# Sorting and routing tokens batch by batch in an attention, expert and dense-layer kernel

## Chip, cores and metric

The kernel runs on one core of one Trainium2 chip. The metric is the device time of one execution in microseconds, the median over runs.

## The reference

Three layers follow one another. Their inputs are drawn at random; `k`, `q`, `v` are 2 batches x 8 heads x 768 tokens x 64.

```python
# 1 linear attention with decay, in blocks of 64 tokens
intra = (q_b k_b^T * Dmask) v_b          # Dmask = lam^(i-j) for i >= j
inter = (q_b * lam_pow) kv_state
out[b] = intra + inter
kv_state = lam^64 * kv_state + (k_b * rev_pow)^T v_b
# 2 mixture of experts, on x = the attention's rows, 1536 x 512, E = 8, F = 1024
logits = x @ w_gate + modality_bias[modality_id]     # modality_id is 0 or 1
e_idx = argmax(logits); gate_w = softmax(logits)[e_idx]
out[mask_e] = gate_w * (relu(x[mask_e] @ w1[e]) @ w2[e])
# 3 dense layer, 512 -> 2048 -> 512
h = x @ w_in; out = (h * clip(h + 3, 0, 6) / 6) @ w_out
```

Everything is float32. Because the rows of the attention are small beside the modality bias, a token's expert is in practice set by its modality.

## The kernel before

Each product in float32 is made of three passes over rounded halves: `hi*hi`, `hi*lo`, `lo*hi`. ScalarE (ACT) makes the `_hi` part of every operand by a copy, VectorE (DVE) makes the `_lo` part as the difference, and TensorE (PE) multiplies. GpSimd (POOL) makes the decayed queries and issues gathers and scatters; SyncE (SP) issues the loads. Each engine runs its own program in order, and semaphores (`s_...`) tie them: `wait_ge` blocks everything behind it on that engine.

**Attention.** 16 steps `n` (2 batches x 4 head pairs x 2 halves of 384 tokens). In iteration `t` of its loop PE issues `scores(t)`, `state_products(t)`, `outputs(t-1)`, `logits(t-2)` and `token_transposes(t-2)`. DVE does `masked_scores(t)` (scores times the decay mask, two instructions) and `states(t)` (the running state, for each of the two heads of a pair and each chunk one 64x64 instruction). POOL does `decayed_queries(n)` (`qsT`), ACT the keys, `feature_rows`, `token_rows` and `store_rows`, which write the rows to a scratch tensor in HBM. The PSUM banks `BA` to `BA+3` take the scores of two steps, so `scores(n)` waits for the masked scores of step n-2. `token_biases` runs on DVE after the last step.

**Routing**, all of it behind the attention and over all 1536 tokens (`NT` = 12 tiles of 128): logits are copied (`lgT`, L655), transposed back, DVE takes the maximum and a one-hot `oh`; PE makes prefix sums of it with a triangle of ones (L941 to L949), which give each token its place `posf` in the order of experts; DVE turns it into a tile number and a lane (`in_tile`, `lane`, `in_lane` L713), PE multiplies these with the parts of the token numbers (`id_parts`, made on POOL L385) to get the sorted ids, and with the parts of the gates. A chain of small DVE instructions on one partition makes `tab`, the table of slots: for each slot its expert and its first column, and the number of slots. POOL gathers the rows from the scratch by the sorted ids, one tile of 128 rows an instruction (L395); DVE or ACT weighs a tile by its gates, PE transposes it (`sorted_transposes`), ACT and DVE write it to `x_hi` and `x_lo`. Between these PE runs `keep_warm` matmuls over zeros (L851).

**Expert slots.** A slot is 400 sorted columns that one expert is applied to; an expert with more tokens gets further slots. In step `j` of 10 PE issues `first_product(j)` (12 matmuls) for j below 8, and for j of 2 and more `second_product(j-2)` (12 matmuls). `h_hi` (ACT) and `h_lo` (DVE) are made between them, as are the parts of the weights, `w_hi` and `w_lo`, of the next pair. The first weight parts of slot 0 are converted in the stage before it. SP loads the weights of a slot by its table entry, pair by pair (`load_slot`); in slot 0 the load of the lower weights `w2` of the first pair waits until the first four gathers have landed (`first_rows`). Slot 0 also takes the transposes of tiles 4 to 11, one a step. Slots 1 and on are a loop. After a slot `results_hi` and `results_lo` write its results back over `x_hi` and `x_lo`, ahead of the next slot's `h_hi` and `h_lo`.

**Dense layer.** Three groups of 512 columns, 16 steps each, and a scatter of 128 rows by the sorted ids to the output, four to a group.

Of the kernel before, what the change touches and what calls it, by code (L numbers as in the profile page):

```python
# [20 lines left out]
C_END = C_TRI8 + 64  # L21
C_LANE = C_END + 8
# [6 lines left out]
def shape_constants(B, S, H, E, F_slot):  # L29

    T = B * S
    k_max = -(-T // F_slot)
    n_slots = k_max + E - 1
# [7 lines left out]
    c[:, C_END:C_END + T // GROUP] = GROUP * (1 + np.arange(T // GROUP))  # L41
    c[:, C_LANE:C_LANE + P] = np.arange(P) - P
    c[:, C_COUNT:C_COUNT + T // P] = 1 + np.arange(T // P)
    c[:, C_TILE:C_TILE + T // P] = P * np.arange(T // P)
# [6 lines left out]
def build(nc, qk, kv, lam, mod_id, w_gate, mod_bias, w1, w2, w_in, w_out, cst_in, out):  # L51
# [12 lines left out]
    KMAX = -(-T // SLOT)  # L64
    NSLOT = KMAX + E - 1
    GRP = GROUP
    NGRP = T // GRP
    XW = SLOT + T + SLOT
    J1, J2 = F1 // P, F2 // P
    SCALE6 = 1.0 / 6.0  # L70
    LGW = (T // P) * E


    x_dram = nc.dram_tensor("x_scratch", (T, D), F32, kind="Internal").ap()

    ctx = ExitStack()
    with ctx:
# [21 lines left out]
        lane = sb("lane", [P, NT], BF16)  # L99
        tile1 = sb("tile1", [P, NT])  # L100
        in_tile = sb("in_tile", [P, NT, NT])
        id_parts = sb("id_parts", [P, NT, 2, NT], BF16)
        gate_parts = sb("gate_parts", [P, NT, 3, NT], BF16)
        g_part = sb("g_part", [P, 3, NT], BF16)
        g_rest = sb("g_rest", [P, NT])
        gate_s = sb("gate_s", [P, NT])
        ids = sb("ids", [P, NT], I32)
        gate = sb("gate", [P, NT])
        lg = sb("lg", [P, NT, E])
        mx = sb("mx", [P, NT])  # L110
        dif = sb("dif", [P, NT, E])
        lgs = sb("lgs", [P, NT, E])
        ex = sb("ex", [P, NT, E])
        wgt = sb("wgt", [P, NT, E])
        wmx = sb("wmx", [P, NT])
        oh = sb("oh", [P, NT, E], BF16)
        cntf = sb("cntf", [P, E])
        cnt = sb("cnt", [P, E], BF16)
        posw = sb("posw", [P, NT, E])
        posf = sb("posf", [P, NT])  # L120
# [5 lines left out]
        s_incl_e = sb("s_incl_e", [1, E])  # L126
        s_excl_e = sb("s_excl_e", [1, E])
        off_e = sb("off_e", [1, E])
        shift_e = sb("shift_e", [1, E])
        g1 = sb("g1", [1, NSLOT, E])  # L130
        g2 = sb("g2", [1, NSLOT, E])
        g3 = sb("g3", [1, NSLOT, E])
        tabf = sb("tabf", [1, 2 * NSLOT + 1 + NGRP])
        tab = sb("tab", [1, 2 * NSLOT + 1 + NGRP], I32)
        near = sb("near", [1, NGRP, NSLOT])
# [5 lines left out]
        w_raw = sb("w_raw", [P, 4, 2, 1024])  # L141

        xo = sb("xo", [P, 4, CW])
# [7 lines left out]
        dbl = sb("dbl", [P, 2, 2, DH + P], stack=early)  # L151
# [7 lines left out]
        xT = sb("xT", [P, 2, CW], stack=early)  # L159
        early.close()  # L160

        w_hi = sb("w_hi", [P, 2, 2, 1024], F32R)
        w_lo = sb("w_lo", [P, 2, 2, 1024], F32R)
        h_hi = sb("h_hi", [P, 4, GRP], F32R)
        h_lo = sb("h_lo", [P, 4, GRP], F32R)
        sorting = ExitStack()
        in_lane = sb("in_lane", [P, NT, P], BF16, stack=sorting)
        srt = sb("srt", [P, NT, D], stack=sorting)
        sorting.close()
        relu6 = sb("relu6", [P, 2, GRP])  # L170
        gated = sb("gated", [P, 2, GRP])
        y = sb("y", [P, 4, D])

        ps = ctx.enter_context(nc.psum_tensor("ps", [P, 8, 512], F32))
        BA, BU, BO = 0, 4, 5
        BL, BX = 6, 7
        BP, BC, BS, BG = 7, 5, 4, 6
# [58 lines left out]
        s_seq = sem("s_seq")  # L236
# [12 lines left out]
        def states_before(n):  # L249
            return 10 * (n // 2) + 6 * (n % 2)  # L250
# [13 lines left out]
        def _(sp):  # L264
# [43 lines left out]
            sp.wait_ge(s_tab, 1)  # L308
            n_slot = sp.value_load(tab[0:1, 2 * NSLOT:2 * NSLOT + 1], min_val=KMAX, max_val=NSLOT)

            def load_weights(pairs_before, p, up, down, between=None):

                r = p % 4

                if late(2 * (pairs_before + p - 3)):
                    sp.wait_ge(s_wlo, 2 * (pairs_before + p))
                cols = slice(p * 2 * P, (p + 1) * 2 * P)
                sp.dma_start(w_raw[:, r, 0, :].rearrange("p (c f) -> p c f", c=KC),
                             up(cols)).then_inc(s_w[r][0], 16)
                if between is not None:  # L320
                    between()
                sp.dma_start(w_raw[:, r, 1, :].rearrange("p (c d) -> p c d", c=2),
                             down(cols)).then_inc(s_w[r][1], 16)
# [6 lines left out]
            def load_slot(s, between=None):  # L330
                e = sp.value_load(tab[0:1, one(s)], min_val=0, max_val=E - 1)
# [6 lines left out]
            load_slot(0, first_rows)  # L338
            with sp.Fori(1, n_slot) as s:
                load_slot(s)  # L340
# [8 lines left out]
        def _(pool):  # L349
# [24 lines left out]

            for n in range(NH):
# [5 lines left out]
            pool.wait_ge(s_cst, 16)  # L381
            pool.wait_ge(s_til, 1)
            for z in range(2):
                sq = [P, NT, NT]
                pool.tensor_tensor(id_parts[:, :, z, :], in_tile[:, :, :],  # L385
# [730 lines left out]
```

## Time and profile before

| | |
|---|---|
| median of 3 runs | 509.73 us (509.58 to 509.86) |
| profiled execution, its own time | 511.41 us |
| its span, first to last instruction | 509.6 us |
| PE, DVE, ACT, POOL busy | 96%, 50%, 40%, 10% |
| bytes moved by DMA | 65.35 MB, mean 128 GB/s |

The times in the profile are counted from the start of the span. A row of a timeline or a chain begins with its start and its length; a group of rows with its line, engine and operation, and gives the count, the busy time and the mean of one. Busy PE time is modelled from pipelined matmuls: consecutive starts tell the pace better than one duration.

### The profile page before, as it was taken

To read this page: it belongs to the slowest core of one execution; us is meant where nothing else is said; L and a number is where in the kernel's file an instruction comes from. 1 tells how busy PE (TensorE), PEld (TensorE's weight loads), DVE (VectorE), ACT (ScalarE), POOL (GpSimd) and SP (SyncE) were. 2 spreads that over 40 slices of the span, in tenths; PEclk is the share of its full clock that TensorE was granted. 3 is DMA by queue.
4 is the path that set the end of the run, shared out by engine and by line. 5 is a ranking of instruction groups with operands and counts; after the bars stand their busy time and mean duration, and the time that the engine had idled before them with its cause. 6 is when DMAs were issued, how large, how long until landed. Compare 5 with 4: busy or idle time off the path is not lost.

```text
span 509.6 us, 7939 instructions
## 1 busy us (share of the span) xinstructions
PE 487.1 (96%) x2936; PEld 414.6 (81%) x2941; DVE 253.3 (50%) x443; ACT 203.8 (40%) x318; POOL 49.0 (10%) x61
## 2 busy tenths in 40 slices
PE   6999966899999999999999999999999999999995
PEld 3777743799999999999888888888888888888884
DVE  7666675664543634543545533444543344553332
ACT  2255520664523433343444433444433435443331
POOL 4233305400000000000000000300000030000003
PEclk9999996899999999999999999999999999999999
DMA  6899624993242333324222332422233242220002
GB/s 172 224 365 289 207 64 137 326 313 134 84 145 104 119 128 117 130 92 157 82 82 84 116 130 86 163 86 84 91 132 108 83 166 82 84 82 1 1 1 82
DMA packets 48336, 65.35 MB, mean 128 GB/s; under 512 B 4784, under 2 KB 32304, under 8 KB 48304
## 3 DMA queue, kind: packets, MB, share of 16 engines
q1 hardware_dynamic: 39840, 55.09, 32.5%
q0 software_dynamic: 1920, 6.29, 3.3%
q10 hardware_dynamic: 6544, 3.54, 2.3%
q8 instruction: 21, 0.34, 0.3%
q14 instruction: 11, 0.09, 0.1%
HBM read 58.22 MB, written 6.29 MB: 127 GB/s over the span
## 4 chain that ended last, share of the span: by engine, by line
PE 89%; DMA 4%; DVE 4%; POOL 1%; issue 1%; ACT 0%; SPq 0%; DVEq 0%; POOLq 0%; ACTq 0%
PE ps L1019 13%; PE ps L1017 13%; PE ps L1018 13%; PE ps L987 13%; PE ps L985 13%; PE ps L986 13%; PE ps L864 2%; PE ps L895 2%; DMA kv_in<-in_kv 2%; PE ps L891 2%; PE ps L875 1%; DMA w_raw<-in_moe_w 1%; PE ps L921 1%; PE ps L907 1%; DVE dbl L596 1%
## 5 line engine op out<-in xcount | busy, mean ns | idle before, releaser
L749 DVE TENSOR_TENSOR w_lo<-w_raw,w_hi 128x1024 fp32r<-128x1024 f32 x80 | 94.7, 1222 | 66.8 <-ACT w_hi L482 66.7
L985 PE MATMUL ps<-x_hi,w_hi 128*128 128x512 f32 (+2 forms) x320 | 119.9, 375 | 1.4 <-issue 0.8
L987 PE MATMUL ps<-x_hi,w_lo 128*128 128x512 f32 (+2 forms) x320 | 119.5, 374 | 0.0
L986 PE MATMUL ps<-x_lo,w_hi 128*128 128x512 f32 (+2 forms) x320 | 119.5, 373 | 0.0
L482 ACT ACTIVATE w_hi<-w_raw 128x1024 fp32r<-128x1024 f32 x80 | 80.6, 1052 | 55.8 <-PE ps L1019 50.9
L820 DVE SCALAR_TENSOR_TENSOR gated<-relu,ps 128x512 f32<-128x512 f32 x48 | 33.0, 687 | 101.2 <-ACT relu L546 100.3
L546 ACT ACTIVATE relu<-ps,half 128x512 f32<-128x512 f32 x48 | 33.0, 687 | 117.7 <-PE ps L987 117.7
L1017 PE MATMUL ps<-w_hi,h_hi 128*128 128x512 f32 x192 | 75.6, 394 | 0.0
L1019 PE MATMUL ps<-w_hi,h_lo 128*128 128x512 f32 x192 | 75.5, 393 | 0.0
L1018 PE MATMUL ps<-w_lo,h_hi 128*128 128x512 f32 x192 | 74.9, 390 | 0.0
L985 PEld LDWEIGHTS ps<-x_hi,w_hi 128*128 128x128 f32 x320 | 60.1, 188 | 10.1 <-issue 1.3
L986 PEld LDWEIGHTS ps<-x_lo,w_hi 128*128 128x128 f32 x320 | 60.1, 188 | 8.1
L987 PEld LDWEIGHTS ps<-x_hi,w_lo 128*128 128x128 f32 x320 | 60.1, 188 | 8.0
L403 POOL DMA_INDIRECT out<-y,ids x12 | 12.8, 1066 | 393.6 <-ACT y L533 308.0
L1017 PE MATMUL ps<-h_hi,w_hi 128*128 128x400 f32 x128 | 43.8, 342 | 0.0
L1019 PE MATMUL ps<-h_hi,w_lo 128*128 128x400 f32 x128 | 43.8, 342 | 0.0
L1018 PE MATMUL ps<-h_lo,w_hi 128*128 128x400 f32 x128 | 43.8, 342 | 0.0
L1018 PEld LDWEIGHTS ps<-w_lo,h_hi 128*128 128x128 f32 x192 | 36.1, 188 | 8.4
L1019 PEld LDWEIGHTS ps<-w_hi,h_lo 128*128 128x128 f32 x192 | 36.0, 188 | 8.5
L1017 PEld LDWEIGHTS ps<-w_hi,h_hi 128*128 128x128 f32 x192 | 36.0, 188 | 8.0
L785 DVE SCALAR_TENSOR_TENSOR h_lo<-ps,h_hi 128x400 fp32r<-128x400 f32 x32 | 18.3, 571 | 36.5 <-ACT h_hi L512 36.3
L512 ACT ACTIVATE h_hi<-ps 128x400 fp32r<-128x400 f32 x32 | 16.1, 502 | 45.5 <-PE ps L987 44.7
(137 smaller groups left out, 478.1 us busy)
## 6 DMA issues: line engine op xcount, KB each, us to landing
w_raw<-in_moe_w SPq DMA_DIRECT2D x32, 512.0 KB, 4.3
w_raw<-in_moe_w_in SPq DMA_DIRECT2D x24, 512.0 KB, 3.3
w_raw<-in_moe_w_out SPq DMA_DIRECT2D x24, 512.0 KB, 5.0
qk_in<-in_qk SPq DMA_DIRECT2D x16, 384.0 KB, 5.3
kv_in<-in_kv SPq DMA_DIRECT2D x15, 384.0 KB, 5.4
x_scratch<-xo ACTq DMA_DIRECT2D x16, 192.0 KB, 4.7
cst<-in_cst SPq DMA_DIRECT2D x1, 404.0 KB, 5.1
kv_in<-in_kv ACTq DMA_DIRECT2D x1, 384.0 KB, 4.0
```

Source lines behind the costliest of these rows:

```text
L482: act.activation(w_hi[:, p % 2, part, :], w_raw[:, p % 4, part, :], ACTF.Copy).then_inc(s_whi, 1)
L512: act.activation(h_hi[:, j % 4, 0:SLOT], ps[:, HB + j % 2, 0:SLOT], ACTF.Relu)\
L546: act.activation(relu6[:, j % 2, :], ps[:, HB + j % 4, :], ACTF.Relu, bias=half6[:, :], scale=SCALE6).then_inc(s_r6, 1)
L749: dve.tensor_tensor(w_lo[:, p % 2, part, :], w_raw[:, p % 4, part, :], w_hi[:, p % 2, part, :].bitcast(F32), ALU.subtract).then_inc(s_wlo, 1)
L785: dve.scalar_tensor_tensor(h_lo[:, j % 4, 0:SLOT], ps[:, HB + j % 2, 0:SLOT], 0.0, h_hi[:, j % 4, 0:SLOT].bitcast(F32), ALU.max, ALU.subtr ...
L820: dve.scalar_tensor_tensor(gated[:, j % 2, :], relu6[:, j % 2, :], 1.0, ps[:, HB + j % 4, :], ALU.min, ALU.mult).then_inc(s_gt, 1)
L985: pe.matmul(bank_out, sh_, mh_, start=(z == 0), stop=False)
L986: pe.matmul(bank_out, sh_, ml_, start=False, stop=False)
L987: ins = pe.matmul(bank_out, sl_, mh_, start=False, stop=(z == len(pairs) - 1))
L1017: pe.matmul(o, a, mv, start=(j == 0), stop=False)
L1018: pe.matmul(o, a, mvl, start=False, stop=False)
L1019: ins = pe.matmul(o, al, mv, start=False, stop=(j == n_j - 1))
```

## The change

Routing is done per batch (`NTB` = 6 tiles), each with its own scratch tensor, prefix sums, gates and slot numbers. Batch 0's pieces stand on DVE, PE, ACT and POOL between the attention's steps of batch 1; batch 1's stand inside the loop of slot 0, and its six tiles are transposed inside slot 1. Slots 0 and 1 (`KMAX` = 2 per batch) are written out and take their entries from a short table `tab0`; the loop begins at slot 2 and takes its own from `tab`, made by `all_slots`. An expert's tokens of batch 0 and of batch 1 are in separate slots, and the padding of 400 columns stands behind each batch. With this go: scores in three PSUM banks instead of four (bank 3, `BR`, is the routing's), one 128x128 state instruction instead of two 64x64, `token_biases` in step 5, several tiles laid over others in SBUF, and two more padding memsets.

```diff
+        def scores_bank(n, hh):
+            return BA + (2 * n + hh) % 3
+        def rows_in(t):
+            return (t // NTB + 1) * SLOT + t * P
...
@@ SP
+                elif r >= 2:
+                    sp.wait_ge(s_o, NH)
...
+            sp.wait_ge(s_tab, 1)
+            load_slot(0, tab0, first_rows)
+            load_slot(1, tab0)
+            sp.wait_ge(s_tab, 2)
...
+            with sp.Fori(KMAX, n_slot) as s:
+                load_slot(s, tab)
@@ POOL
             for n in range(NH):
                 decayed_queries(n)
-                if n == 7:
-                    pool.memset(x_hi[:, :, SLOT + T:XW].bitcast(F32), 0.0).then_inc(s_end, 1)
-                    pool.memset(x_lo[:, :, SLOT + T:XW].bitcast(F32), 0.0).then_inc(s_end, 1)
...
+                if n in (4, 6):
+                    padding(n // 2 - 2)
+                if n == 12:
+                    token_parts(0)
+                if n == 14:
+                    stored_rows(0)
+                    gather(0)
+                    gather(1)
+            for t in range(2, NTB):
+                gather(t)
+            token_parts(1)
+            stored_rows(1)
+            for t in range(NTB, NT):
+                gather(t)
@@ ACT
+                if t == 11:
+                    exponentials(0)
+                if t == NH:
+                    w_hi_part(0, 0, 0, 0)
...
+                    if index == 0 and j == 0:
+                        weigh(5)
+                    if index == 1 and j < NTB:
+                        weigh(NTB + j)
...
+                    if index == 0 and j == 3:
+                        exponentials(1)
+                    if index == 1 and 1 <= j <= NTB:
+                        sorted_hi(NTB + j - 1)
@@ DVE
+                    fresh = ps[:, BU, c * P:(c + 1) * P]
+                    if half == 0 and c == 0:
+                        dve.tensor_copy(st[:, to, tc, :], fresh).then_inc(s_stc, 1)
+                    else:
+                        dve.scalar_tensor_tensor(st[:, to, tc, :], st[:, n % 4, c, :], powers[:, pair, 2 * P - 1:2 * P],
+                                                 fresh, ALU.mult, ALU.add).then_inc(s_stc, 1)
...
             for t in range(NH):
                 masked_scores(t)
                 states(t)
+                if t == 5:
+                    token_biases()
+                if t == 9:
+                    logit_rows(0)
+                if t == 10:
+                    expert_choice(0)
+                if t == 11:
+                    positions(0)
+                if t == 12:
+                    lanes(0)
+                    expert_slots(0)
+                if t == 13:
+                    first_slots()
+                    token_ids(0)
+                if t == 14:
+                    gates(0)
+            sorted_gates(0)
...
+            weigh(0)
+            weigh(1)
+            logit_rows(1)
+            w_lo_part(0, 0, 0)
+            sorted_lo(0)
+            weigh(2)
+            sorted_lo(1)
+            weigh(3)
+            sorted_lo(2)
             sorted_lo(3)
             w_lo_part(0, 0, 1)
             w_lo_part(0, 1, 0)
...
+                    if index == 0 and j == 2:
+                        expert_choice(1)
+                    if index == 0 and j == 4:
+                        positions(1)
+                        lanes(1)
+                    if index == 0 and j == 6:
+                        token_ids(1)
+                        gates(1)
+                        expert_slots(1)
+                    if index == 0 and j == 7:
+                        all_slots()
+                        sorted_gates(1)
...
+            for s in range(KMAX):
+                slot(s, s)
+                results_lo(s, tab0[0:1, KMAX + s:KMAX + s + 1])
@@ PE
-                if n >= 2:
-                    pe.wait_ge(s_am, 2 * (n - 1))
+                if n >= 1:
+                    pe.wait_ge(s_am, 2 * n - 1)
...
+                    if t == 10:
+                        logit_transposes(0)
...
+                if t == 11:
+                    prefix_sums(0)
+                if t == 13:
+                    sort_ids(0)
+                if t == 15:
+                    sort_gates(0)
...
+                    if index == 0:
+                        if j < 2:
+                            sorted_transposes(4 + j)
+                        elif j == 2:
+                            pe.wait_ge(s_xl, NTB)
+                            logit_transposes(1)
+                        elif j == 4:
+                            prefix_sums(1)
+                        elif j == 6:
+                            sort_ids(1)
+                        elif j == 8:
+                            sort_gates(1)
+                    if index == 1 and 1 <= j <= NTB:
+                        sorted_transposes(NTB + j - 1)
```

The new functions hold the same operations as before on half the tiles. `prefix_sums(b)` has 14 matmuls, `sort_ids(b)` 12, `sort_gates(b)` 18. `gates(b)` has 10 DVE operations, `expert_slots(b)` 9 (11 for batch 1), `first_slots()` 9 on two slots, and `all_slots()`, which has no counterpart of its size, works on 18 slots x 8 experts for each batch:

```python
def all_slots():
    for b in range(B):
        dve.tensor_tensor(g1[:, :, b, :], sidx, s_excl_e..., ALU.is_ge)
        link(dve.tensor_tensor(g2[:, :, b, :], sidx, s_incl_e..., ALU.is_ge))
    link(dve.tensor_reduce(e_of, g2..., op=ALU.add))
    link(dve.scalar_tensor_tensor(e_of, second, -float(E), e_of, ALU.mult, ALU.add))
    link(dve.tensor_tensor(g1, g1, g2, ALU.subtract))
    link(dve.tensor_tensor(g1, g1, shift_e..., ALU.mult))
    link(dve.tensor_reduce(out_of, g1..., op=ALU.add))
    # four more operations on one row of 18 or on one element
    dve.tensor_copy(tab[:, :], tabf[:, :]).then_inc(s_tab, 1)
```

`link` puts a wait of DVE on its own last instruction behind it.

## Rows read from the trace of the kernel before

**Rows 1.** The page: busy time, and the chain that ended last.
```profile
PE 487.1 (96%) x2936; PEld 414.6 (81%) x2941; DVE 253.3 (50%) x443; ACT 203.8 (40%) x318; POOL 49.0 (10%) x61
...
PE 89%; DMA 4%; DVE 4%; POOL 1%; issue 1%; ACT 0%; SPq 0%; DVEq 0%; POOLq 0%; ACTq 0%
```

**Rows 2.** Stages: length, busy PE, PEld, DVE, ACT, POOL (count), clock, DMA.
```profile
46.10:69.80 23.70, 23.26 (x361) 18.25 (x360) 15.83 (x52) 11.36 (x25) 5.32 (x6) 1.00 0.59 182
69.80:94.00 24.20, 14.49 (x123) 8.51 (x125) 16.30 (x62) 4.71 (x8) 10.77 (x12) 0.72 0.43 139
94.00:133.10 39.10, 38.53 (x224) 37.76 (x224) 21.29 (x26) 22.12 (x33) 2.49 (x3) 1.00 0.65 225
133.10:167.80 34.70, 34.70 (x193) 34.64 (x192) 15.78 (x20) 13.54 (x20) 0.00 (x0) 1.00 0.34 118
```

**Rows 3.** PE's groups from 69.8 to 94 us: busy, mean ns, idle before.
```profile
L851 PE MATMUL ps<-zeros 128*128 128x512 bf16 x21 | 8.1, 508 | 0.6 <-issue 0.5
```

**Rows 4.** The chain of work, 60 to 120 us: start, length, what.
```profile
90.65 6.57 DMA w_raw<-in_moe_w
97.24 1.07 ACT w_hi L482
...
100.19 0.42 PE ps L985
```

**Rows 5.** The page: one line of the expert slots' matmuls.
```profile
L1017 PE MATMUL ps<-h_hi,w_hi 128*128 128x400 f32 x128 | 43.8, 342 | 0.0
```

**Rows 6.** Timeline, 61 to 88 us: PE's small matmuls of the routing.
```profile
69.92 0.55 PE L914 MATMUL ps<-cst,lgT 96*128 96x96 f32 x4
...
72.50 0.46 PE L943 MATMUL ps<-oh,one_b 128*128 128x88 bf16 x11
...
82.00 1.05 PE L963 MATMUL ps<-gate_parts,in_lane 128*128 128x12 bf16 x36
```

**Rows 7.** Timeline, 45 to 56.5 us: an odd step, and the next two scores.
```profile
49.54 0.94 PE L864 MATMUL ps<-qk_in 64*128 64x128 f32 x12
...
50.59 1.02 DVE L625 TENSOR_TENSOR am<-ps,mask 128x384 f32<-128x384 f32 x2 [0.85 <-DVE st L644]
...
51.52 1.20 DVE L644 SCALAR_TENSOR_TENSOR st<-st,powers,ps 64x64 f32<-64x64 f32 x4
...
52.71 0.94 PE L864 MATMUL ps<-qk_in 64*128 64x128 f32 x12
...
56.22 0.49 PE L864 MATMUL ps<-qk_in 64*128 64x128 f32 x4
```

**Rows 8.** DVE by form, costliest first; the last row from line 590's own answer.
```profile
L644 DVE SCALAR_TENSOR_TENSOR st<-st,powers,ps 64x64 f32<-64x64 f32 x64 | 17.8, 278 | 3.1 <-PE ps L875 1.2
...
L596 DVE SCALAR_TENSOR_TENSOR mask<-dbl,lam_sq 128x128 f32<-128x128 f32 x2 | 0.6, 338 | 0.0
...
L697 DVE TENSOR_TENSOR in_tile<-posf,cst 128x144 f32<-128x144 f32 x1 | 0.3, 302 | 0.0
...
L590 DVE TENSOR_TENSOR lam_sq<-lam_sq x5: 146/164/945, 4.6 to 7.6; 128x2 f32<-128x2 f32 x5
```

**Rows 9.** POOL's timeline.
```profile
7.46 2.06 POOL L370 TENSOR_TENSOR qsT<-qk_in,powers 128x384 f32<-128x384 f32 x2
...
80.86 1.15 POOL L395 DMA_INDIRECT srt<-x_scratch,ids  x1 [3.34 <-DVE ids L725]
```

**Rows 10.** Groups from 94 to 133.1 us, by form.
```profile
L763 DVE TENSOR_TENSOR x_lo<-ps,x_hi 128x512 fp32r<-128x512 f32 x8 | 5.5, 686 | 2.6 <-ACT x_hi L468 2.5
...
L468 ACT ACTIVATE x_hi<-ps 128x512 fp32r<-128x512 f32 x8 | 4.7, 586 | 3.7 <-PE ps L979 3.7
```

**Rows 11.** DVE's timeline at the turn from slot 0 to slot 1.
```profile
136.29 0.57 DVE L785 SCALAR_TENSOR_TENSOR h_lo<-ps,h_hi 128x400 fp32r<-128x400 f32 x1
```

**Rows 12.** Stretches of 2 us; the clock is the last number but two.
```profile
90.00:92.00 2.00, 2.00 (x9) 1.42 (x9) 1.80 (x3) 0.76 (x2) 1.70 (x2) 0.50 0.50 162
92.00:94.00 2.00, 1.19 (x8) 0.60 (x6) 1.71 (x3) 1.21 (x2) 1.39 (x3) 0.96 0.99 369
```

More of the change, by code:

```diff
@@ L20 @@
 C_TRI8 = C_KTHR + 64
-C_END = C_TRI8 + 64
-C_LANE = C_END + 8
+C_LANE = C_TRI8 + 64
 C_TILE = C_LANE + P
@@ L140, in build @@
         x_lo = sb("x_lo", [P, KC, XW], F32R)
-        w_raw = sb("w_raw", [P, 4, 2, 1024])
-        xo = sb("xo", [P, 4, CW])
+        w_raw = [sb(f"w_raw{r}", [P, 2, 1024]) for r in range(2)]
+        w_hi = [sb("w_hi0", [P, 2, 1024], F32R)]
+        w_lo = [sb("w_lo0", [P, 2, 1024], F32R)]
+        in_lane = sb("in_lane", [P, NTB, P], BF16)
+        rows = sb("rows", [P, NTB, D])
+        y = rows[:, 0:4, :]
+        dbl = rows[:, 0:2, 0:2 * (DH + P)].rearrange("p a (h u) -> p a h u", h=2)
+        stage = sb("stage", [P, 4, GRP])
+        xo = stage[:, :, 0:CW]
+        relu6 = stage[:, 0:2, :]
+        gated = stage[:, 2:4, :]
+        xT = sb("xT", [P, 2, CW])
         early = ExitStack()
@@ new lines, in stored_rows, with gather @@
+            def stored_rows(b):
+                for r in range(4):
+                    pool.wait_ge(s_xd[r], 16 * (b + 1) * (NH // B) // 4)
+                pool.wait_ge(s_ids, 2 * b + 1)
+            def gather(t):
+                if t >= 4:
+                    pool.wait_ge(s_srt[t % 4], 16 * (t // 4))
+                pool.indirect_dma_start(out=rows[:, t % NTB, :], out_offset=None, in_=x_dram[t // NTB],
+                                        in_offset=bass.IndirectOffsetOnAxis(ap=ids[:, t:t + 1], axis=0))\
+                    .then_inc(s_srt[t % 4], 16)
@@ new lines, in lanes, with token_ids @@
+            def lanes(b):
+                for z in range(2):
+                    tiles = slice(3 * z, 3 * z + 3)
+                    dve.tensor_tensor(in_lane[:, tiles, :], lane_b[:, :].unsqueeze(1).to_broadcast([P, 3, P]),
+                                      lane[:, tiles].unsqueeze(2).to_broadcast([P, 3, P]), ALU.is_equal)\
+                       .then_inc(s_hot, 3)
+            def token_ids(b):
+                dve.wait_ge(s_sid, 2 * b + 1)
+                tiles = slice(b * NTB, (b + 1) * NTB)
+                dve.tensor_copy(ids[:, tiles], ps[:, BR, R_ID:R_ID + NTB]).then_inc(s_ids, 1)
+                dve.tensor_scalar(out_ids[:, tiles], ps[:, BR, R_ID:R_ID + NTB], float(b * S), None, ALU.add)
@@ L777, in _, with slot @@
             w_lo_part(0, 1, 0)
-            def slot(s, first=False):
-                if not first:
-                    results_lo(s - 1)
+            def slot(s, index=None):
                 for j in range(J1):
@@ L790, in slot @@
                         w_lo_part(4 * s, j // 2 + 2, 0)
-                    if first:
+                    if index == 0 and j < 2:
                         sorted_lo(4 + j)
-            slot(0, first=True)
-            with dve.Fori(1, n_slot) as s:
+                    if index == 0 and j == 2:
[11 more added lines that the diff above has]
+                    if index == 1 and 1 <= j <= NTB:
+                        sorted_lo(NTB + j - 1)
+            for s in range(KMAX):
+                slot(s, s)
+                results_lo(s, tab0[0:1, KMAX + s:KMAX + s + 1])
+            dve.wait_ge(s_tab, 2)
+            n_slot = dve.value_load(tab[0:1, 3 * NALL:3 * NALL + 1], min_val=B * KMAX, max_val=NALL)
+            with dve.Fori(KMAX, n_slot) as s:
                 slot(s)
+                results_lo(s, tab[0:1, bass.ds(NALL + s, 1)])
             for g in range(NGRP):
```

551 lines of the change are left out of this document (267 added, 284 removed).

## The prediction

> **What bounds the kernel now.** I read the page first: TensorE (PE) is busy 96% of the span and holds 89% of the chain that ended last [rows 1]. A share of busy time is an average, so the next view is the stages. Three of the four stages shown are full of PE work: the second half of attention (23.26 of 23.70 us), slot 0 (38.53 of 39.10) and slot 1 (34.70 of 34.70). The one from 69.8 to 94.0 is not: PE is busy for 14.49 of 24.20 us at a mean clock of 0.72 [rows 2], and 21 of its matmuls, 8.1 us, are `zeros` ones that compute nothing [rows 3]. The reader is to see that this is where the end of the kernel is set by something else. The chain names it: copy of the logits, the routing arithmetic on VectorE (DVE), the gathers, then the first weights, which reach ScalarE (ACT) at 97.24 and hold PE until 100.19 [rows 4]. The first product of slot 0 starts at 94.00, where the stages are cut [rows 2]. So a gap of 24.2 us lies between the attention and the slots, and 0.6 us more inside slot 0 (`h_lo` stands behind the weight part that was late; its third first product could start at 99.6 and starts at 100.19).
>
> **What does not change.** Slots: expert matmuls are x128 per line, 32 to a slot, so 4 slots [rows 5]. Worked out from the reference's inputs, each batch has 383 tokens for expert 0 and 385 for expert 7. Per batch that is one slot of 400 each, again 4 in all. Slots 2 and 3 and the three groups behind them keep their work.
>
> **Part 1, what the second half of attention takes on.** PE gets per batch: 2 logit transposes (4 cost 0.55, so 0.28), 14 prefix-sum matmuls (a pitch of 0.04: 0.55), 12 id matmuls and 18 gate matmuls (36 took 1.05 at full clock, 0.029 each: 0.35 and 0.52) [rows 6]. Sum 1.7 us, all on the path, as PE has no idle time there.
> DVE is the doubtful engine. A step costs it two masked scores (1.02) and the states: 1.20 in an odd step, two short copies more in an even one [rows 7]. The edit replaces two 64x64 operations of 0.28 to 0.30 by one 128x128, which the trace has from SBUF only, at 0.34 [rows 8]; bounds 0.28 (no dearer) and 0.60 (no gain). I take 0.37, the near row plus a little for PSUM. States then cost 1.04 and 0.74, and a step 1.9 us of the 3.34 that PE needs (49.54 to 52.71, an odd one, is 3.17; the even one behind it, to 56.22, 3.51). Spare: 1.4 a step.
> Routing of batch 0 on DVE, by the nearest row, 144 elements in 0.30, where there will be 36 or 48 [rows 8]: logit copy 0.4; expert choice 8 operations at 0.25 = 2.0; positions 1.4; lane masks 2 x 0.6 = 1.2; expert slots 1.6; first slots 1.3; ids 0.3; gates 2.0. Together 10.2 us in seven steps, spare 9.8. It nearly fits, so order decides. I followed both queues from `scores(10)`. PE is held 0.1 to 0.3 us where step 14 waits for `states(13)` behind lane masks and expert slots, and about 1.0 us before `outputs(15)`, which waits for `states(15)` behind `gates(0)`. So attention ends 1.7 + 1.1 = 2.8 us later, at 72.6. The three score banks instead of four cost nothing: `scores(t)` now waits for the first half of `masked_scores(t-1)`, which ends at 51.1 in a step where the next scores start at 52.71 [rows 7]; without that cover it would cost DVE's lateness in full. `token_biases` (1.7 us) moves to step 5, where DVE is idle half the time, and into time that waits for loads.
> The POOL queue: `qsT(15)` now stands behind two gathers (1.15 for one [rows 9]) and their wait for the ids; I get 67.1 for its end, and `outputs(15)` starts at 69.3, so that is covered. Four padding memsets instead of two end before the queries they precede are needed.
> **The port.** At 7.65 an operation on 2 elements took 0.94 us, where its fellows take 0.15 to 0.16, while POOL ran `qsT` [rows 8, 9]. The Trainium skill (SBUF — State Buffer, section "SBUF: two separate sides") says that a VectorE operation with two SBUF inputs and a GpSimd one that reads SBUF exclude each other for a whole instruction; that row agrees. The routing operations are of that kind; the score and state ones read PSUM. `qsT` runs 1.0 us in each step. By my order most of them fall on PSUM work; I charge one collision, 1.0 us; bounds 0 and 6 (one in each of six steps).
>
> **Part 2, between attention and slot 0.** Ids, gates, table, gathers of rows 0 and 1 and the first upper weights are ready. Left are four tiles: transpose, ACT copy (0.59), DVE difference (0.69) [rows 10], and the weighing, which I take at 0.5. DVE also has the logit copy of batch 1 (0.4) and a weight part (1.23) there. In its order DVE ends `sorted_lo(3)` 6.3 us behind the last token transposes. Gathers 2 to 5 are issued from 67.4 on, 1.27 apart; the third and fourth land near 72, before DVE wants them. SP's queue: the first lower weights wait for the fourth gather, so they are issued at 72.5; in before the second upper part took 6.6 us under load [rows 4], which gives 79.6 here, and `w_lo` 82.4. It is wanted at 84.2. First product: 72.6 + 6.3 + 1.0 (port) = 79.9, against 94.00. Gain 14.1 us. Bounds: 76.5 (1.7 for attention, no waits, 5.0 for the tiles) and 84.5.
>
> **Part 3, slot 0.** The 0.6 us of wait go. Batch 1's 44 small matmuls and 2 transposes come: 1.7, and 0.3 for the seams around four groups. The transposes of batch 0's tiles 4 and 5 stay; the other six go to slot 1, no change in sum. `logit_transposes(1)` waits for `sorted_lo(5)` behind two weight parts: 0.4. Net +1.8. DVE has 14 of 38 us taken here by `h_lo` and weight parts and gets 12 more before the table, and each `h_lo` has some 5 us of slack.
>
> **Part 4, the turn to slot 1.** Here DVE runs `all_slots` ahead of `results_lo(0)` and slot 1's first `h_lo`. It has 4 operations of 144 elements (0.30) and 4 of 288 (0.44 at the same slope), 8 small: 4.3 us. In before `h_lo(0)` of slot 1 ends at 136.86 and PE wants it at 137.6: 0.7 us of slack [rows 11]. With weights and the table DVE is done at 11.5 us after PE's step 8 begins; PE, with the gate matmuls and one transpose, wants it at 9.7. Stall 1.8 us; bounds 0 and 4. `weigh(6)` on ACT waits for the gates behind `all_slots` too, and holds `h_hi(0)` and `transposes(6)`; it lies inside the same 1.8.
>
> **Sum.** -14.1 + 1.8 + 1.8 = -10.5 us. Against the profiled span, 509.6, that is 499.1. That execution took 511.41 in all, 1.8 more than its span; the runs' median is 509.73, so I take the difference from the median: 499.2 us. No change means within 0.2%, 1.0 us, about what a measurement can tell here.
>
> **Rivals.**
> *A, DVE becomes the bound of the attention.* For it: 21.3 us of DVE work against 21.7 of PE in steps 10 to 15, and the collision row. If `qsT` blocks one operation in each of six steps, DVE needs 27.3 and the stage grows by 7.3 instead of 3.8: 499.2 + 3.5 = 502.7; with 4 instead of 1.8 at the turn, 504.9. Against: DVE's PSUM work lies under `qsT` in every step shown. The Trainium skill's rule on the port (SBUF — State Buffer, section "SBUF: two separate sides"), if every step has its meeting, gives just this case. Chance 0.22.
> *B, all of it hides.* No stall in attention, none at the turn, no collision: -17.5 + 2.0 - 0.6 = -16.1, less 0.4 that stays: 494.0. For it: many small waits are mine, from an order followed. Chance 0.13.
> *C, the clock.* In the old gap it stood at 0.50 while PE had little to do, and again from 90 to 92, and was back to 0.96 at 92 to 94 [rows 12]. The new gap is 7 us with transposes and `zeros` matmuls all through. If slot 0 starts at the lower of the levels (1.2 GHz) for two of those stretches, 4 us, it loses 2: 501.2. It lies in the range; 0.08 by itself.
> *D, weights.* If gathers land late, each us of that moves the lower weights and the second upper part; the slack is 1.8 us, beyond it one for one. 4.8 us (the longest idle before a gather's reader was 2.7) would give 502. Chance 0.04.
> *E, the other side: a fifth slot.* It decides if one expert of a batch has over 400 tokens: 34.7 us more, 533.9. The counts 383 and 385 speak against it: 0.01.
>
> **How the numbers follow.** The forecast, 496.5 to 501.5, has 0.52. The range 495.0 to 504.0 leaves out about half of B and a third of A, and E. Faster by over 0.2%: all but E and a tail of A in which several bounds meet, 0.97; same 0.01; slower 0.02.
>
> **What would show it.** Last token transposes near 72.6; first product near 80 and no wait for `w_lo` at the third one; slot 0 at 39.1 - 2.6 (six transposes of 0.44 that move on) + 1.8 = 38.3 us, slot 1 at 34.7 + 2.6 + 1.8 = 39.1; a wait for `h_lo` of 1 to 2 us early in slot 1; slots 2 and 3 at 34.7 each. It is wrong if DVE, at 90% or more through steps 11 to 15, holds `scores` or `outputs` in several steps; if `h_lo` waits appear inside slot 0; or if the gap's clock reaches into slot 0.

## The result and the profile after

The changed kernel takes 503.75 us (median of 4 runs, 503.31 to 506.98) against 509.80 for the kernel before on the same chip. The ratio is 0.9875, its 95% interval 0.9845 to 0.9904: faster by 1.2%, 6.0 us, where 10.5 were forecast. The median lies in the range of 495.0 to 504.0, 0.25 us from its upper end, and outside the inner band of 496.5 to 501.5. The profiled execution took 503.31 us, with a span of 501.5; all that follows compares it with the span of 509.6 before, so it explains 8.1 us.

The page of the kernel after, its busy times and its chain, against [rows 1]:

```profile
PE 477.8 (95%) x2930; PEld 410.1 (82%) x2933; DVE 260.1 (52%) x456; ACT 204.0 (41%) x319; POOL 52.3 (10%) x65
...
PE 85%; DVE 7%; SPq 2%; issue 2%; DMA 1%; POOL 1%; ACT 1%; ACTq 0%; DVEq 0%
```

PE lost 9.3 us of busy time, 6.7 of it in the `zeros` matmuls, yet DVE's share of the chain rose from 4 to 7%. Where, the stages say. Stages of the kernel after: length, busy PE, PEld, DVE, ACT, POOL (count), clock, DMA share, GB/s; cut at `scores(10)`, at the end of the last token transposes and at the first product; the last row is a stretch of one slot's length behind the first two:

```profile
32.00:49.50 17.50, 14.38 (x206) 11.35 (x202) 12.02 (x28) 6.57 (x15) 6.06 (x6) 0.90 0.72 227
49.50:77.80 28.30, 25.02 (x409) 20.19 (x409) 23.39 (x80) 11.62 (x27) 11.94 (x14) 1.00 0.74 229
77.80:84.40 6.60, 3.81 (x25) 2.24 (x24) 4.68 (x7) 4.38 (x8) 0.00 (x0) 1.00 0.93 277
164.00:198.70 34.70, 34.70 (x194) 34.70 (x193) 15.73 (x21) 13.53 (x20) 0.00 (x0) 1.00 0.36 122
```

The gap of 24.2 us is now one of 6.6, at full clock. Slots behind it are as full as before [rows 2]. New are 3.1 us without PE work and a clock of 0.90 in a stretch *ahead* of everything that the change was weighed for: `scores(10)` starts at 49.53, before at 46.03. The timeline there, the kernel after, 30 to 38 us, with DVE, POOL and the score matmuls:

```profile
30.76 1.00 POOL L377 TENSOR_TENSOR qsT<-qk_in,powers 128x384 f32<-128x384 f32 x1 [2.18 <-PE ps L988]
30.93 3.65 DVE L636 CAST tri_b<-cst 128x128 bf16<-128x128 f32 x1
31.36 0.94 PE L957 MATMUL ps<-qk_in 64*128 64x128 f32 x12
31.70 1.43 POOL L384 MEMSET x_hi<- 128x1600 f32 x1
31.77 2.88 DVE L637 CAST one_b<-cst 128x128 bf16<-128x128 f32 x1
33.07 1.43 POOL L385 MEMSET x_lo<- 128x1600 f32 x1
34.46 1.03 POOL L377 TENSOR_TENSOR qsT<-qk_in,powers 128x384 f32<-128x384 f32 x1
34.57 1.01 DVE L638 CAST lane_b<-cst 128x128 bf16<-128x128 f32 x1
36.86 1.02 DVE L656 TENSOR_TENSOR am<-ps,mask 128x384 f32<-128x384 f32 x2
37.57 0.94 PE L957 MATMUL ps<-qk_in 64*128 64x128 f32 x12 [2.63 <-DVE am L656]
```

The three casts are the start of `token_biases`. The first begins under `qsT` and ends at 34.58, just behind the second padding memset; the third ends as the next `qsT` does. Together they hold DVE from 30.93 to 35.58. The second cast's row starts at 31.77, as `qsT` ends, and ends with the first one's: so something of the first went on between two instructions of POOL, but neither was finished before POOL's memsets were. `masked_scores` and so PE's `scores(7)` stand behind them. Then PE pays again, in the clock (stages as above, of the kernel after):

```profile
38.00:40.00 2.00, 1.51 (x25) 1.35 (x23) 1.89 (x6) 0.00 (x0) 0.00 (x0) 0.78 0.35 116
40.00:42.00 2.00, 2.00 (x23) 1.55 (x20) 0.50 (x2) 0.21 (x1) 0.10 (x1) 0.50 0.00 1
```

Added up over the starts of `scores`: at step 6 the kernel is 0.95 us ahead of before (31.36 against 32.31). To step 7 it takes 6.21 instead of 3.88, 2.33 more, and to step 8 5.28 instead of 3.16, 2.12 more: 0.49 of wait for the states and 1.6 at the lower of the clock's levels. From there on the steps are equal, and 3.50 remain. The 0.95 us ahead are a matter of the execution: in a second profiled execution of the same kernel (run once more below) `scores(6)` starts at 32.33 and `scores(10)` at 50.55. So the length from `scores(6)` to `scores(10)` is the better measure. It is 13.72 us before, and 18.17 and 18.22 in these two.

The routing of batch 0, the kernel after. First DVE and POOL, then PE's waits there:

```profile
52.75 1.00 POOL L377 TENSOR_TENSOR qsT<-qk_in,powers 128x384 f32<-128x384 f32 x1 [2.82 <-PE ps L988]
52.77 0.20 DVE L686 TENSOR_REDUCE mx<-lg 128x6 f32<-128x48 f32 x1
53.01 0.80 DVE L688 TENSOR_TENSOR dif<-lg,mx 128x48 f32<-128x48 f32 x1
...
62.93 1.00 POOL L377 TENSOR_TENSOR qsT<-qk_in,powers 128x384 f32<-128x384 f32 x1 [2.17 <-PE ps L988]
63.07 0.87 DVE L761 SCALAR_TENSOR_TENSOR shift_e<-s_excl_e,off_e 1x8 f32<-1x8 f32 x1
...
69.44 0.96 POOL L403 DMA_INDIRECT rows<-x_scratch,ids  x1 [0.30 <-issue]
69.75 1.72 DVE L730 CAST g_part<-gate 128x6 bf16<-128x6 f32 x1
70.42 1.01 POOL L377 TENSOR_TENSOR qsT<-qk_in,powers 128x384 f32<-128x384 f32 x1
71.59 0.98 POOL L403 DMA_INDIRECT rows<-x_scratch,ids  x1 [0.16 <-issue]
71.71 0.17 DVE L732 CAST g_part<-g_rest 128x6 bf16<-128x6 f32 x1
```

```profile
64.68 0.94 PE L957 MATMUL ps<-qk_in 64*128 64x128 f32 x12 [0.81 <-DVE am L656]
...
72.58 0.61 PE L1040 MATMUL ps<-gate_parts,in_lane 128*128 128x6 bf16 x18 [0.92 <-DVE gate_parts L735]
...
74.35 0.44 PE L984 MATMUL ps<-qsT,st 128*64 128x128 f32 x4 [1.17 <-DVE st L673]
...
81.33 0.66 PE L1080 MATMUL ps<-cst,rows 128*128 128x128 f32 x4 [1.75 <-DVE rows L834]
...
84.39 0.45 PE L1086 MATMUL ps<-x_hi,w_hi 128*128 128x400 f32 x1 [0.98 <-DVE x_lo L839]
```

Three operations of 0.15 to 0.21 us in quiet took 3.39 together: 2.9 us more. The first two have two SBUF inputs and met one `qsT` each. The third (`g_part`, 6 elements wide) has one SBUF input; it began under a gather's issue and waited to the end of the `qsT` behind it. A gather's issue does not hold an operation at every moment: a cast of the same size ran its 0.17 us inside the next one (71.71). And not every operation with one SBUF input is held: the `TENSOR_REDUCE` at 52.77 ran its 0.20 us inside the `qsT` of 52.75. From `scores(10)` to the end of the last token transposes the kernel takes 28.3 us. That is the 23.7 of before, 1.8 more of PE work and 2.9 of PE's waits (0.81, 0.92 and 1.17 in the rows above). The gap behind is 6.55, and the first product starts at 84.39 (before 94.00).

At the turn, the kernel after, DVE and PE, against [rows 11]:

```profile
120.55 0.29 DVE L781 TENSOR_TENSOR g<-cst,s_excl_e 1x144 f32<-1x144 f32 x1
...
124.55 0.18 DVE L795 CAST tab<-tabf 1x55 int32<-1x55 f32 x1
```

```profile
128.24 0.42 PE L1086 MATMUL ps<-x_hi,w_hi 128*128 x1 [1.49 <-DVE h_lo L860]
```

The table takes 4.2 us of DVE and PE waits 1.49 once. Slot 0 takes 37.4 us (84.39 to 121.82; before 39.25), slot 1 38.9 (before 34.9, without the six tiles), slots 2 and 3 together 69.4 (before 70.0). In sum from first product to the dense groups: 145.7 against 144.15. So the 8.1 us are 9.6 of earlier start less 1.6 given back (rounded).

### The profile page after: what moved, and what is told of

The parts are those of the page before. It is cut to its first block, busy times and chain, and to the rows that moved or that the text cites. A ratio compares the mean times of both kernels' runs of the same rounds, so it can differ in the third digit from the quotient of the medians.

```text
span 501.5 us, 7881 instructions
## 1 busy us (share of the span) xinstructions
PE 477.8 (95%) x2930; PEld 410.1 (82%) x2933; DVE 260.1 (52%) x456; ACT 204.0 (41%) x319; POOL 52.3 (10%) x65
## 4 chain that ended last, share of the span: by engine, by line
PE 85%; DVE 7%; SPq 2%; issue 2%; DMA 1%; POOL 1%; ACT 1%; ACTq 0%; DVEq 0%
PE ps L1086 13%; PE ps L1118 13%; PE ps L1120 13%; PE ps L1088 13%; PE ps L1087 13%; PE ps L1119 13%; PE ps L988 1%; PE ps L984 1%; PE ps L957 1%; PE ps L1080 1%; DVE am L656 1%; DMA kv_in<-in_kv 1%; DVE st L673 1%; DVE tri_b L636 1%; PE ps L1048 1%
## 5 line engine op out<-in xcount | busy, mean ns | idle before, releaser
L912 DVE SCALAR_TENSOR_TENSOR stage<-stage,ps 128x512 f32<-128x512 f32 x48 | 33.0, 687 | 100.9 <-ACT stage L578 100.1
L578 ACT ACTIVATE stage<-ps,half 128x512 f32<-128x512 f32 x48 | 33.0, 688 | 117.3 <-PE ps L1088 117.3
L428 POOL DMA_INDIRECT out<-rows,out_ids x12 | 12.8, 1066 | 362.9 <-ACT rows L567 277.4
L905 DVE TENSOR_TENSOR h_lo<-stage,h_hi 128x512 fp32r<-128x512 f32 x48 | 32.9, 685 | 0.3
```

The lines of the kernel that those rows point to most:

```text
L578: act.activation(relu6[:, j % 2, :], ps[:, HB + j % 4, :], ACTF.Relu, bias=half6[:, :], scale=SCALE6).then_inc(s_r6, 1)
L905: dve.tensor_tensor(h_lo[:, j % 4, :], gated[:, j % 2, :], h_hi[:, j % 4, :].bitcast(F32), ALU.subtract).then_inc(s_hlo, 1)
L912: dve.scalar_tensor_tensor(gated[:, j % 2, :], relu6[:, j % 2, :], 1.0, ps[:, HB + j % 4, :], ALU.min, ALU.mult).then_inc(s_gt, 1)
```

## The experiments

Each ratio is to the kernel before on the same chip, with its 95% interval; the changed kernel's is 0.9875 (0.9845 to 0.9904). The first run's interval lies clear of that. Those of the second and third overlap with it, so what their edits do is read from the stages of their traces. The theory on trial: the missing time lies in `token_biases` under POOL's memsets, not in the routing that was moved. Its rivals: the table at the turn, the gathers in POOL's queue, the weights' order.

**The biases two steps later.** DVE finds POOL idle there, but for one `qsT`.

```diff
-                if t == 5:
+                if t == 7:
                     token_biases()
```

> The changed kernel with `token_biases` behind step 7 of the attention in place of step 5; all else as it is. Theory 1 (the casts of `token_biases` are held by GpSimd's queries and two padding memsets that follow one another in step 5, and TensorE stops behind them and falls to its lower clock): no cast is longer than about 1.2 us, `scores(10)` starts near 46 us in place of 49.53, and the time is 3 to 4 us under the changed kernel's, near 500. Rival (the 3.5 us come from the loads of the first half of attention, or from three score banks and the wider state instruction): `scores(10)` stays near 49.5, the time near 503.5.

499.80 us (499.29 to 503.47); ratio 0.9772 (0.9711 to 0.9832). Timeline of this kernel:

```profile
38.54 1.00 POOL L377 TENSOR_TENSOR qsT<-qk_in,powers 128x384 f32<-128x384 f32 x1 [1.98 <-PE ps L988]
38.70 0.92 DVE L636 CAST tri_b<-cst 128x128 bf16<-128x128 f32 x1
39.54 0.21 DVE L637 CAST one_b<-cst 128x128 bf16<-128x128 f32 x1
...
45.81 0.94 PE L957 MATMUL ps<-qk_in 64*128 64x128 f32 x12
```

The first cast still meets `qsT` (0.92), the others take 0.21, and `scores(10)` starts at 45.81. From `scores(6)` to it are 13.35 us, 4.8 less than the 18.17. Its profiled execution, though, took 503.47. It fell to the clock's lower level twice, behind the waits in step 15 and at the start of slot 0 (stages of this kernel):

```profile
72.00:74.00 2.00, 2.00 (x22) 1.47 (x19) 0.00 (x0) 0.49 (x1) 0.71 (x1) 0.62 0.85 296
...
84.00:86.00 2.00, 2.00 (x8) 1.98 (x7) 1.49 (x2) 0.65 (x2) 0.00 (x0) 0.50 1.08 389
```

From first product to the dense groups it took 147.97 us against 145.73 in the changed kernel: the clock's price there is 2.2 us. From `scores(10)` to the end of the last token transposes it took 29.66 instead of 28.31, with the same waits: 1.35 us more.

**The padding moved instead.** The biases stay in step 5; the four memsets go behind the sixth gather.

```diff
-                if n in (4, 6):
-                    padding(n // 2 - 2)
...
                 gather(t)
+            padding(0)
+            padding(1)
             token_parts(1)
```

> The changed kernel with the four padding memsets moved on GpSimd's queue from steps 4 and 6 to behind the sixth gather; `token_biases` stays in step 5. Theory 1: the casts then meet at most one decayed-query instruction (1 us), `scores(10)` starts near 46 to 46.5 us, the time is 3 to 4 us under the changed kernel's. Rival (the place of `token_biases` in DVE's order, 1.7 us of work ahead of the next masked scores, is the cost, whatever GpSimd does): `scores(10)` stays over 48.5 us. The memsets themselves run in the gap before slot 0, where DVE's weighing could meet them: up to 1.4 us given back there.

502.09 us (501.54 to 503.68); ratio 0.9831 (0.9768 to 0.9894). `tri_b` takes 0.92, the other casts 0.21, and `scores(10)` starts at 46.07, again 13.35 us behind `scores(6)`. The biases are still in step 5, so it was the memsets that held the casts, and not the place in DVE's order. But the memsets now meet the gap before slot 0 (timeline of this kernel, and one stretch of 2 us):

```profile
75.32 1.22 DVE L821 TENSOR_TENSOR w_lo<-w_raw,w_hi 128x1024 fp32r<-128x1024 f32 x1 [1.24 <-ACT w_hi L498]
75.64 1.45 POOL L384 MEMSET x_hi<- 128x1600 f32 x1
...
77.02 1.45 POOL L385 MEMSET x_lo<- 128x1600 f32 x1
77.35 1.40 DVE L834 TENSOR_SCALAR rows<-rows,gate_s 128x512 f32<-128x512 f32 x1
...
78.80 0.73 PE L1080 MATMUL ps<-cst,rows 128*128 128x128 f32 x4 [2.68 <-DVE rows L834]
...
80.00:82.00 2.00, 2.00 (x7) 0.94 (x5) 0.79 (x2) 0.89 (x3) 0.00 (x0) 0.50 1.07 370
```

The weighing (0.48 in quiet) took 1.40, and PE waited 2.68 for it instead of 1.75. The gap grew by more, from 6.55 to 8.3 us: 0.9 are the wait, and 0.8 stand behind it, where the granted clock was 0.50. Beside it stands an operation that was not held: `w_lo`, with two SBUF inputs, ran its 1.22 (1.23 elsewhere) across a memset, which reads nothing. It had begun first, and the memset was not held by it either (1.45 against 1.43).

**The table later.** `all_slots` goes from slot 0's step 7 to slot 1's step 3.

```diff
                     if index == 0 and j == 7:
-                        all_slots()
                         sorted_gates(1)
+                    if index == 1 and j == 3:
+                        all_slots()
```

> The changed kernel with `all_slots` moved from the end of slot 0 to step 3 of slot 1; `sorted_gates(1)` stays. Theory 2 (the 4.1 us of table work ahead of `results_lo(0)` cause the wait early in slot 1): TensorE's 1.5 us wait for `h_lo` in slot 1 goes, slot 1 is 1.5 us shorter, the time 1.2 to 1.7 us less. Rival (the wait comes from `results_hi` and the weighing on ScalarE): the wait moves to ScalarE's `h_hi` and at least 1 us of it stays. A second rival: the table comes too late for the weights of slot 2, and a wait for the first `w_hi` appears at the start of slot 2.

502.56 us (501.43 to 504.45); ratio 0.9823 (0.9758 to 0.9887). The wait of 1.49 is gone and no other came: first product to dense groups takes 144.00 us, 1.7 less.

**The suspect alone, in the kernel before.** Only `token_biases` moves to step 5 of the kernel before, and its two memsets one step up so that they meet.

```diff
                 states(t)
+                if t == 5:
+                    token_biases()
...
-                if n == 7:
+                if n == 6:
                     pool.memset
```

> The kernel before, with `token_biases` behind step 5 and its two padding memsets behind the queries of step 6 in place of 7: the meeting alone, without any routing by batch. Theory 1: the first cast takes 3 us or more, TensorE waits about 3 us near 32 to 37 us of the span, and the time is 2.5 to 4.5 us over the kernel before (512.3 to 514.3). Rival (loads, banks or the state instruction): within 0.5 us of the kernel before.

515.89 us (515.03 to 517.64, 10 runs); ratio 1.0100 (1.0073 to 1.0128): 5.5 us slower, above what was expected. `scores(10)` starts 4.8 us later, at 50.87, as much as the same meeting costs in the changed kernel (18.17 against 13.35). The other 0.7 were not followed up. Timeline of this kernel:

```profile
31.67 0.22 DVE L606 CAST one_b<-cst 128x128 bf16<-128x128 f32 x1
31.70 1.04 POOL L370 TENSOR_TENSOR qsT<-qk_in,powers 128x384 f32<-128x384 f32 x1 [3.38 <-PE ps L896]
31.80 3.76 DVE L607 CAST lane_b<-cst 128x128 bf16<-128x128 f32 x1
```

Two casts ahead of `qsT` take 0.22; the one that meets it takes 3.76. The suspect is enough by itself, with nothing of the routing moved.

**Do the repairs add?** First the changed kernel once more, unedited, as the base:

> The changed kernel as it is, once more, beside the kernel before and three variants on one chip. All theories: ratio to the kernel before 0.985 to 0.989; `scores(10)` at 49.5 to 51 us. It is the measure for the next three.

504.85 us (503.65 to 507.26, 6 runs); ratio 0.9881 (0.9856 to 0.9906). `scores(10)` starts at 50.55. Then the biases in step 7 and the table in slot 1, both edits as above:

> The changed kernel with both earlier edits: `token_biases` behind step 7, `all_slots` in step 3 of slot 1. If the two costs are separate they add: 3.5 to 4.5 us for the first and 1.7 for the second, so 5 to 6 us under the changed kernel, a ratio of 0.974 to 0.979 to the kernel before. Rival (one hides behind the other): 4.5 us or less.

498.25 us; ratio 0.9744 (0.9723 to 0.9765), 6.6 us under the base. They add. Then all gathers of batch 0 behind the last `qsT` as well:

```diff
-                if n == 14:
-                    stored_rows(0)
-                    gather(0)
-                    gather(1)
-            for t in range(2, NTB):
+            stored_rows(0)
+            for t in range(NTB):
                 gather(t)
```

> As the one before, and all six gathers of batch 0 behind the last decayed queries (two were ahead of them). Theory 3 (the cast of `gates(0)`, 1.72 us where its fellows take 0.17, is held by the second gather and the queries behind it, one after another): the cast takes 1.1 us or less, TensorE's waits before `sort_gates(0)` and `outputs(15)`, 0.9 and 1.2 us, shrink by 0.6 us or more in sum. Rival (that cast waits for ScalarE's exponentials or its own chain): it stays at 1.7 us. Time 0.5 to 1.5 us under the one before, or the same where later rows 0 and 1 take it back.

497.03 us; ratio 0.9710 (0.9689 to 0.9731). The interval overlaps with that of the kernel ahead of it, so this step is likely and not certain. The row of `g_part` in this kernel, with the gather it meets, and, below it, in the one ahead:

```profile
64.91 1.15 POOL L403 DMA_INDIRECT rows<-x_scratch,ids  x1 [0.17 <-issue]
65.68 0.34 DVE L727 CAST g_part<-gate 128x6 bf16<-128x6 f32 x1
```

```profile
65.28 1.73 DVE L730 CAST g_part<-gate 128x6 bf16<-128x6 f32 x1
```

PE's waits of 0.93 and 1.16 there became 0 and 0.87. With no `qsT` behind the gather the cast ended with the gather's issue, 0.17 us more than in quiet.

**The first weights earlier**, on the kernel with two repairs:

```diff
-                if t == NH:
+                if t == NH - 1:
                     w_hi_part(0, 0, 0, 0)
...
             weigh(1)
-            logit_rows(1)
             w_lo_part(0, 0, 0)
+            logit_rows(1)
```

> As c1, and the first weight part is converted earlier: on ScalarE in step 15 in place of 16, on DVE ahead of the copy of batch 1's logits in place of behind it. Theory 4 (in the gap before slot 0, 6.6 us, the conversion stands ahead of the last token rows on ScalarE and ahead of `sorted_lo(0)` on DVE, so TensorE waits 1.75 us before the third tile's transposes): that wait falls under 0.7 us, the gap to 5.0 us or less, and the time is 1.2 to 2 us under c1. Rival (the gap is set by the transposes, copies and differences of four tiles in turn): gap and time stay within 0.4 us.

498.17 us; ratio 0.9742 (0.9724 to 0.9760), where 1.2 to 2 us less were expected: no difference to be measured. PE's wait in the gap fell from 1.68 to 1.07 only, as the first tiles' ACT copies stand behind `token_rows(15)` and the issue of its store.

**All four edits**, and then the last store issued behind two of those copies:

> All edits so far in one: `token_biases` behind step 7, `all_slots` in slot 1, the gathers behind the last queries, the first weight part converted early. If the gathers' 1.2 us and the weights' 0.6 us of the gap add: about 496.5 us, ratio 0.969 to 0.972 to the kernel before. Rival (rows 0 and 1, which now land later, push the early weight part back, and it stands ahead of nothing): as the run with the gathers alone, 0.971 to 0.973.

495.24 us (494.37 to 496.45); ratio 0.9711 (0.9687 to 0.9734). That is the ratio of the kernel without the early weights (0.9710), which was the expectation's rival: on this measure the fourth edit adds nothing. The store's edit:

```diff
-                    store_rows(t - 2)
+                    if t - 2 < NH - 1:
+                        store_rows(t - 2)
...
                 sorted_hi(t)
+                if t == 1:
+                    store_rows(NH - 1)
```

> As the one before, and ScalarE issues the store of the last rows behind its first two `sorted_hi` copies in place of ahead of them. Theory 5 (in the run with early weights `sorted_hi(0)` still came 0.5 us behind the last token rows, because the issue of their store, 0.4 us, stood ahead of it): the gap from the last transposes of attention to the first product is 0.4 to 0.8 us shorter, and the time as much. Rival (the third and fourth tile's weighing and differences on DVE set the gap): no change over 0.2 us.

495.44 us (494.00 to 495.99); ratio 0.9709 (0.9686 to 0.9731): the same. The gap shrank from 5.8 to 5.3 us, and slot 0 gave it back. Waits of this last kernel, ACT and PE:

```profile
78.83 1.06 ACT L495 ACTIVATE w_hi<-w_raw 128x1024 fp32r<-128x1024 f32 x1 [2.52 <-DMA w_raw<-in_moe_w]
...
82.18 0.66 PE L1081 MATMUL ps<-cst,rows 128*128 128x128 f32 x4 [0.61 <-ACT rows L478]
```

The next bound here is the weights' transfer: the first product starts 1.3 us earlier than in the kernel with four edits, but this weight part is converted at the same time (78.83, there 78.82). ACT stood 2.52 us for it, there 1.20, and PE 1.2 in two waits behind that, there none.

**The casts on ACT**, in the changed kernel, the rest of `token_biases` and the memsets in place. This tells apart whether it is casts that are held, or whatever DVE does there.

```diff
-                dve.tensor_copy(tri_b[:, :], cst[:, C_TRI:C_TRI + P])
...
+                if t == 5:
+                    act.wait_ge(s_cst, 16)
+                    act.activation(tri_b[:, :], cst[:, C_TRI:C_TRI + P], ACTF.Copy)...
```

> The changed kernel with its padding memsets where they are, and the three casts of constants alone moved from DVE to ScalarE in step 5. If what GpSimd holds is the casts (one SBUF input, float32 to bfloat16) and the integer operations behind them are not held: `scores(10)` starts near 46 us and the time is 3 us or more under the changed kernel's. Rival (every DVE operation with one SBUF input is held, so the first integer operation on `mod_raw` waits for the memsets in the casts' place): `scores(10)` stays over 48.5 us and the held operation is `mod_bit`, 2.5 us or longer. ScalarE's casts: 0.3 us each in both cases.

504.51 us (502.54 to 505.86); ratio 0.9877 (0.9846 to 0.9909), no better than the changed kernel. `scores(10)` starts at 49.60, 16.97 us behind `scores(6)`: three casts less on DVE gave 1.2 us, and 3.6 of the meeting remain. DVE, POOL and ACT there:

```profile
32.02 1.00 POOL L378 TENSOR_TENSOR qsT<-qk_in,powers 128x384 f32<-128x384 f32 x1 [2.60 <-PE ps L992]
32.19 3.60 DVE L644 TENSOR_SCALAR mod_n<-mod_f 128x12 f32<-128x12 f32 x1
...
33.67 0.31 ACT L519 ACTIVATE tri_b<-cst 128x128 bf16<-128x128 f32 x1 [0.44 <-ACT stage L465]
...
34.33 1.43 POOL L386 MEMSET x_lo<- 128x1600 f32 x1
```

ACT's casts run at 0.31 in the midst of a memset. DVE's `mod_n`, 12 elements wide with one SBUF input, waits through `qsT` and two memsets (0.17 in quiet). So it is not the cast itself and not its size, and ACT's copies are not held. It is not every operation of DVE with an SBUF input either, as the `TENSOR_REDUCE` above shows. Seen held are casts and `TENSOR_SCALAR`s with one SBUF input, and operations with two under `qsT`.

## Why the prediction missed where it did

**What bounded the kernel** was read rightly: the gap fell from 24.2 to 6.6 us, slots 2 and 3 and the dense part stayed, and there are four slots (rival E is out; so is B, as PE waits both in the attention and at the turn).

**Part 1 failed, mostly in one step: "`token_biases` (1.7 us) moves to step 5, where DVE is idle half the time, and into time that waits for loads."** It was costed at nothing by DVE's idle share. Its 1.7 us became 5.9 (30.93 to 36.8), because POOL ran four instructions back to back, and no load covered it. It cost 4.8 us between `scores(6)` and `scores(10)`, 3.1 of waits and 1.6 at the lower clock; against the kernel before only 3.5 are seen at `scores(10)`, as this execution was 0.95 ahead by chance and the one before took 0.4 longer for the stretch (13.72) than the 13.35. Three runs show it: undone, the stretch takes 13.35 instead of 18.17; the memsets gone, it takes 13.35 as well; alone in the kernel before, the meeting makes it 4.8 us longer and the kernel 5.5 slower. The sentence on the memsets, that they end before the queries they precede are needed, was true and asked the wrong thing: what DVE does meanwhile.

**The port charge in the same part** was too small as well: it reckoned with one meeting, and there were three, for 2.9 us of DVE time. On PE the forecast had 1.1 us of waits in a stage of 26.5, and 1.0 for the port beside it; the stage took 28.3, with 2.9 of waits. How much of each wait is the port's was tried for the last two alone: with `g_part` at 0.34 they fell from 2.1 to 0.9. The prediction had read only one kind of DVE operation as exposed. The Trainium skill (SBUF — State Buffer, section "SBUF: two separate sides") gives the lock to a VectorE operation in a 2-port mode too, whatever the GpSimd instruction is, and ties only the case of two SBUF inputs to a GpSimd one that reads SBUF. The runs agree in both halves: casts and `tensor_scalar` held by memsets (3.65, 3.60, 1.40), `w_lo` with two inputs not (1.22). Whether the held operations ran in such a mode, no trace shows by itself. Rival A was thus the right mechanism at the wrong place: it expected the routing pieces under `qsT`, and the larger half was the casts under the memsets, four steps ahead of the first of these pieces. That the time lies between its 502.7 and 504.9 is luck, as its sum is another one. The other prices of this part held: the 128x128 state operation takes 0.36 (0.37 taken), and PE's additions 1.8 (1.7). The three score banks are the link over which DVE's lateness reached PE at `scores(7)` and `scores(14)` (2.63 and 0.81, both waits for `am`), as the prediction had said for a step without cover. Whether a fourth bank would have saved any of it was not tried; in the kernel before, which has four, the same meeting held PE for 3.52 us one group later, at the states.

**Part 2** came close: 6.55 us for the gap against 6.3, with no wait for the lower weights at the third product (rival D is out). The first product comes at 84.39 instead of 79.9, 4.5 late: 3.4 of it stood already at `scores(10)` (49.53 against 46.1), 0.8 came in the stage behind it, port charge counted, and 0.3 in the gap.

**Part 3** was charged too much: slot 0 takes 37.4 instead of 38.3, and slots 2 and 3 are 0.6 us shorter than before. Which of the inserts is cheaper than forecast was not tried.

**Part 4** held: 1.49 us of wait (1.8 taken), `all_slots` 4.2 (4.3). The edit that moves it shortened the slots by 1.7.

The sum of the spans is -8.1 instead of -10.5: the start 4.5 us later than forecast, the slots 2.0 cheaper. That the median lies in the range is in part luck: the two errors have opposite signs, and with the first alone it would be 505.8. The medians differ by less, 6.0, as the profiled execution before took 511.41 us, 1.6 over its median, and the one after 503.31, 0.4 under its own.

**Rival C**, a slot 0 that starts at the lower clock, is real but not in every execution: the profiled ones of three edited kernels have it and take 147.97 and 148.01 us from first product to the dense groups (145.73 in the changed kernel's, which has it not), or 146.31 with the table moved (144.00): 2.2 to 2.3 us. It is not a matter of the kernel alone: of the five executions with the biases in step 7, the profiled one has a mean clock of 0.985 and a span of 501.6, the four others 0.989 to 0.998 and 497.5 to 498.3. What sets it off stays open.

The best versions, with three and with four edits, take 0.971 of the kernel before (497.03 and 495.24 us, on two chips): 2.3 times the gain of the change as it was.

## What to carry to other kernels

Idle time of DVE is no cover by itself: a cast, a `TENSOR_SCALAR` or an operation with two SBUF inputs is priced by what POOL runs at that moment, and a string of POOL instructions counts as one. Ahead of a move, lay DVE's operations beside POOL's queue in the target step, memsets included, and put SBUF-only work where POOL has no more than one instruction. What POOL is relieved of lands in another stage: the memsets cost PE 0.9 us again in the gap before the first product, and 0.8 more went by there at the lower clock.

## What the runs showed that had not been expected

- A DVE operation that meets POOL is not finished between two of its instructions that follow one another: one cast of 0.21 us took 3.65, through `qsT` and two memsets, and 3.76 in the kernel before.
- The price of a wait in PE can be larger than the wait: 3.1 us of waiting was followed by 1.6 us of loss at the clock's lower level, 0.50 from 40 to 42 us, though PE was busy 2.00 of 2.00 there. It need not be: with the same waits of 0.9 and 1.2 us in step 15, the stage from `scores(10)` took 28.3 us in five profiled executions, and 29.5 to 29.7 in three whose clock fell there.
- The same gap before slot 0 (6.5 to 6.8 us) was followed by a clock of 1.00 in some profiled executions and of 0.50 for some 5 us of slot 0 in three others. Nothing tried here explains it, and part of the spread between runs of one kernel (499.29 to 503.47) may come from it.
